# A gated-memory attention in front of a mixture of experts: the attention reordered as a pipeline by chunks

## The diff under test

The four `iteration(u)` become `step(k)` over chunks, for k from -4 to 24. In step k TensorE turns the outputs of chunk k - 2 back to rows, makes the scores of chunk k - 1 and the key values of k - 2, transposes the inputs of chunk k and the decay of chunk k + 4, and makes the outputs and key rows of k - 1 and the phases of k + 4. ACT, DVE and POOL follow the same steps; the elementwise work of one unit, which takes whole-unit instructions, is dealt out to the three steps of a unit. The arrays of product, root, sine and cosine become two; those of turned q and k become one. q and k are loaded by chunk, and m_out's late copy and the expert weights at other points of the order. In the outputs, the products with the mask go over the two halves of heads (`r`) inside the loop over pairs (`g`), so that consecutive matmuls write alternate halves of the PSUM partitions. The work itself stays as it was.

```diff
-        a2_flat, th_flat = [cols(take(NW), NW) for _ in range(2)]
+        th_flat, q_flat, k_flat = [cols(take(NW), NW) for _ in range(3)]
+        v_sb = [cols(take(ND), ND).rearrange("p (i h d) -> p i h d", i=K, h=H) for _ in range(2)]
+        m2_f, w1_f, sn_f, cs_f = [[None, None] for _ in range(4)]
+        m2_f[1], w1_f[1], sn_f[1] = [cols(take(NW), NW) for _ in range(3)]
+        half_way = top[0]
...
-        qt, kt = [], []
...
+        qt, kt = [[unit_cols(cols(take(NW), NW)) for _ in range(2)] for _ in range(2)]
...
+        AHEAD = 4
+        PICKED = 9
...
-            def load_qk(n):
+            def load_qk(k):
+                n, i = divmod(k, K)
                 if n:
-                    sp.wait_ge(q_done, K * n)
-                    sp.wait_ge(k_done, K * n)
-                for dst, src in ((qp, q), (kp, k)):
-                    for i in range(K):
-                        sp.dma_start(dst[:, i, :, 0:D], unit_of(src, n)[:, i]).then_inc(qk_loaded, 16)
+                    sp.wait_ge(q_done, k - K + 1)
+                    sp.wait_ge(k_done, k - K + 1)
+                for dst, src in ((qp, q), (kp, k_in)):
+                    sp.dma_start(dst[:, i, :, 0:D], unit_of(src, n)[:, i]).then_inc(qk_loaded[i], 16)
 
             def load_v(u):
...
+            def step(k):
+                n, i = divmod(k, K)
+                p = n + 2
+                if i == 1 and k >= PICKED + 1 and (k - PICKED - 1) % C == 0:
+                    tag_rows((k - PICKED - 1) // C)
+                if i == 2 and k >= PICKED + 2 and (k - PICKED - 2) % C == 0:
+                    scatter_rows((k - PICKED - 2) // C, 0, K)
+                if i == 0 and 0 <= n < U:
+                    for x in range(K):
+                        root_prod(n, x)
+                if i == 0 and k >= PICKED + 3 and (k - PICKED - 3) % C == 0:
+                    scatter_rows((k - PICKED - 3) // C, K, C)
+                if 0 <= k < K * U:
+                    turn_q(n, i)
+                if i == 0 and 0 < p < U:
+                    add_squares(p)
+                if i == 1 and 0 < p < U:
+                    ratio_seed(p)
+                if i == 2 and 0 <= p < U:
+                    sum_angles(p)
 
...
+            pool.wait_ge(w_split[0], 1)
+            nc.gpsimd.tensor_tensor(w1_ring[1][:, 0], stage[0], w1_ring[0][:, 0].bitcast(fp32), ALU.subtract
+                                    ).then_inc(w_split[0], 1)
...
             def whole_turns(n, i):
                 k0 = chunk_at(n, i)
                 act.wait_ge(phase_done, k0 + 1)
+                if n >= 2:
+                    act.wait_ge(qt_done, chunk_at(n - 2, i) + 1)
+                    act.wait_ge(kt_done, chunk_at(n - 2, i) + 1)
+                S.activation(sn[n % 2][:, i], by_pair(psum[:, PH_BANK, :]), ACT.Identity, bias=ROUND).then_inc(whole_done, 1)
+
+            def seed_inv_log(n):
+                act.wait_ge(scan_done, K * (n + 1))
+                if n >= 2:
+                    act.wait_ge(kt_done, K * (n - 1))
+                    act.wait_ge(prod_done, K * (n - 1))
+                S.activation(w1_f[n % 2], m2_f[n % 2], ACT.Ln, scale=4.0).then_inc(isq_done, 1)
+
+            def seed_inv(n):
+                act.wait_ge(isq_done, 3 * n + 1)
+                S.activation(w1_f[n % 2], w1_f[n % 2], ACT.Exp, scale=-0.5).then_inc(isq_done, 1)
+                act.wait_ge(isq_done, 3 * n + 2)
 ...
+            def step(k):
+                n, i = divmod(k, K)
+                m, p, a = n + 1, n + 2, k + AHEAD
+                if 0 < a <= K * U:
+                    whole_turns(*divmod(a - 1, K))
+                if k >= 2:
+                    rows_out(k - 2)
+                if i == 0:
+                    if 0 <= n < U:
+                        sines(n)
+                        cosines(n)
+                    if n < U:
+                        logs()
+                    if 0 < p < U:
+                        squares(p)
+                if i == 1 and 0 < p < U:
+                    seed(p)
+                    damp(p)
+                if i == 2:
+                    if 0 <= m < U:
+                        seed_inv(m)
+                        trig()
+                    if 0 < p < U:
+                        angle(p)
+                if k == -1:
+                    fold_rows(0, fold_out)
+                if k == K * U:
+                    act.wait_ge(q_done, K * U)
                     act.wait_ge(phase_done, K * U)
                     upper_first(0)
...
             def turn_k(n, i):
                 k0 = chunk_at(n, i)
                 if i == 0:
                     dve.wait_ge(sin_done, n + 1)
                     dve.wait_ge(cos_done, n + 1)
-                if n >= 2:
-                    dve.wait_ge(y_done, chunk_at(n - 2, i) + 1)
+                if n:
+                    dve.wait_ge(y_done, k0 - K + 1)
+                    dve.wait_ge(ktt_done, 2 * states_before(k0 - K + 1))
                 src = by_pair(psum[:, K_BANK, :])
-                V.tensor_tensor(kt[n % 2][0][:, i], src, cs[:, i], ALU.mult)
-                V.tensor_tensor(kt[n % 2][1][:, i], src, sn[:, i], ALU.mult).then_inc(kt_done, 1)
+                V.tensor_tensor(kt[0][:, i], src, cs[n % 2][:, i], ALU.mult)
+                V.tensor_tensor(kt[1][:, i], src, sn[n % 2][:, i], ALU.mult).then_inc(kt_done, 1)
...
+            def step(k):
+                n, i = divmod(k, K)
+                m, p, a = n + 1, n + 2, k + AHEAD
+                if 0 < a <= K * U:
+                    turn(*divmod(a - 1, K))
+                    if (a - 1) % K == K - 1:
+                        ends((a - 1) // K)
+                if i == 2 and k >= PICKED + 2 and (k - PICKED - 2) % C == 0:
+                    weigh((k - PICKED - 2) // C)
+                if i == 2 and 0 < p < U:
+                    ratio(p)
+                if k == -1:
+                    fold_cols(0, m3t_early)
+                    fold_cols(1, m3t_early)
+                if 1 <= k <= K * U:
+                    mask(k - 1)
+                if k >= 2 and (k - 2) % C < C - 1:
+                    state(k - 2)
+                if 0 <= k < K * U:
+                    weigh_inputs(n, i)
+                    turn_k(n, i)
+                if i == 1 and k >= PICKED + 1 and (k - PICKED - 1) % C == 0:
+                    place((k - PICKED - 1) // C)
+                if 0 <= a < K * U:
+                    scan(*divmod(a, K))
+                if i == 0 and k >= PICKED and (k - PICKED) % C == 0:
+                    pick((k - PICKED) // C)
+                if i == 1 and 0 < p < U:
+                    unit_check(p)
+                    clip(p)
+                if i == 2 and 0 <= m < U:
+                    inverse(m)
+                if k == 0:
+                    clear_y()
+                if k == K * U - 2:
                     judge()
                     dve.wait_ge(okay_sum, 1)
                     V.tensor_scalar(bad, psum[:, RANK_BANK, OKAY_COL:OKAY_COL + 1], P * FL - 0.5, None, ALU.is_lt).then_inc(bad_ready, 1)
...
             def inputs_t(n, i):
                 k0 = chunk_at(n, i)
-                if i == 0:
-                    pe.wait_ge(qk_loaded, (n + 1) * 16 * 2 * K)
+                pe.wait_ge(qk_loaded[i], (n + 1) * 16 * 2)
                 if k0:
                     pe.wait_ge(kt_done, k0)
-                pe.wait_ge(ktt_copied, 2 * keys_before(n, i))
...
             def key_rows(k0):
                 u, i = divmod(k0, K)
-                pe.wait_ge(kt_done, k0 + 1)
-                pe.wait_ge(qm_done, min(K * U, inputs_before(k0)))
-                pe.wait_ge(kt_done, min(K * U, inputs_before(k0)))
+                pe.wait_ge(qm_done, min(K * U, k0 + 2))
+                pe.wait_ge(kt_done, min(K * U, k0 + 2))
...
-                for r in range(2):
-                    pe.wait_ge(att_masked, 2 * k0 + r + 1)
-                    for g in range(HP):
+                for g in range(HP):
+                    for r in range(2):
+                        if g == 0:
+                            pe.wait_ge(att_masked, 2 * k0 + r + 1)
                         last = mm(psum[HB * r:HB * r + D, Y_BANK, g * P:(g + 1) * P], v_sb[u % 2][:, i, 2 * g + r, :],
                                   att[:, k0 % 2, HP * r + g, :], start=(g == 0), stop=(c == 0), skip_group_check=True)
...
+            def step(k):
+                n, i = divmod(k, K)
+                a = k + AHEAD
+                if k >= 2:
+                    rows_t(k - 2)
+                if 1 <= k <= K * U:
+                    scores(k - 1)
+                if k >= 2 and (k - 2) % C < C - 1:
+                    key_values(k - 2)
+                if k >= PICKED + 1 and (k - PICKED - 1) % C == 0:
+                    pe.wait_ge(turn_done, min(K * U, a))
+                    rank_rows((k - PICKED - 1) // C, rank_done, hot_done)
+                if k == -1:
+                    fold_t(0, m3_early)
+                    fold_t(1, m3_early)
+                    fold(0, m3t_early, mo_early)
```

(83 more changed lines are left out.)

323 lines of the change are left out of this document (77 added, 246 removed).

## What the kernel has to compute

```python
# q, k, v, a_re, a_im: (4, 8, 768, 48)
mag = sqrt(a_re^2 + a_im^2);  scale = min(mag, 0.999) / (mag + 1e-6)
a_re_n, a_im_n = a_re * scale, a_im * scale
for t in range(768):                                  # S is 48 x 48 for each batch and head
    S_re, S_im = ar*S_re - ai*S_im + k[t] v[t]^T,  ar*S_im + ai*S_re     # ar, ai: row t of a_re_n, a_im_n
    y[t] = q[t] . S_re
x = y as 3072 rows of 384
x = gate * relu(x @ w1[e]) @ w2[e]                    # e: expert with the largest x @ w_gate, 8 experts, 1024 wide
out = ((x @ m1) * (x @ m2)) @ m3 @ m_out
```

## Baseline

| | |
|---|---|
| median of 3 runs | 1079.65 us (1076.02 to 1081.0) |
| profiled execution, its own time | 1073.14 us |
| its span in the profile | 1071.4 us |
| PE busy, matmul | 959.4 us (90%) |
| DVE / ACT / POOL busy | 413.2 / 413.5 / 375.5 us |
| attention | from about 24 us to about 412 us of the span |
| chain that ended last | PE 75%, DVE 9%, POOL 5%, ACT 5%, issue 5% |

### One profiled run, no edit

The page is one execution under the profiler, slowest core; times in us unless marked ns, Lnnn a source line. Parts: engine busy times, 40 slices in busy tenths (PEclk is TensorE's granted clock), DMA queues, the critical chain, the costliest instruction groups (busy, mean ns, idle before and its releaser), DMA issues.

```text
span 1071.4 us, 17935 instructions
## 1 busy us (share of the span) xinstructions
PE 959.4 (90%) x6799; PEld 851.3 (79%) x6799; DVE 413.2 (39%) x701; ACT 413.5 (39%) x622; POOL 375.5 (35%) x230
## 2 busy tenths in 40 slices
PE   1688996977888787998999999999899999999996
PEld 1577885876887675687999999999788989898986
DVE  3667776657565524024222222222231222222130
ACT  6686874755574232233222222222231222222221
POOL 6536344463453342077257364770001001010101
PEclk9899997988889787999999999999999999999999
DMA  8552351432307133562353345340110101000000
GB/s 203 102 119 52 63 112 32 103 90 45 67 24 207 63 122 123 203 210 90 104 163 97 104 156 163 115 146 31 45 38 23 45 15 45 15 23 8 30 1 30
DMA packets 160150, 91.80 MB, mean 86 GB/s; under 512 B 128576, under 2 KB 152896, under 8 KB 160064
## 3 DMA queue, kind: packets, MB, share of 16 engines
q1 hardware_dynamic: 147344, 67.81, 23.4%
q10 hardware_dynamic: 9648, 13.30, 3.9%
q0 software_dynamic: 3072, 9.49, 2.3%
HBM read 71.77 MB, written 18.81 MB: 85 GB/s over the span
## 4 chain that ended last, share of the span: by engine, by line
PE 75%; DVE 9%; POOL 5%; ACT 5%; issue 5%; DMA 1%; SPq 1%; ACTq 0%; POOLq 0%; DVEq 0%
PE psum L1898 18%; PE psum L1835 12%; PE psum L1857 12%; PE psum L1910 9%; PE psum L400 7%; PE psum L1711 4%; PE psum L1649 3%; PE psum L1666 2%; PE psum L1674 2%; PE psum L1685 2%; PE psum L1580 1%; PE psum L1582 1%; POOL arena L653 1%; POOL arena L664 1%; POOL arena L665 1%
## 5 line engine op out<-in xcount | busy, mean ns | idle before, releaser
L1898 PE MATMUL psum<-x2t,ring 128*128 128x512 f32 x864 | 197.1, 389 | 0.0
L1898 PEld LDWEIGHTS psum<-x2t,ring 128*128 128x128 f32 x864 | 162.1, 188 | 33.4
L400 PE MATMUL psum<-arena 128*128 128x128 f32 x925 | 131.2, 284 | 35.6 <-DVE arena L1116 21.2
L400 PEld LDWEIGHTS psum<-arena 128*128 128x128 f32 x925 | 109.7, 146 | 50.3 <-issue 28.2
L1835 PE MATMUL psum<-ring,f_xt 128*128 x558 | 137.2, 400 | 4.4 <-DVE f_xt L1489 4.4
L1857 PE MATMUL psum<-ring,f_ht 128*128 x744 | 137.1, 339 | 2.0 <-DVE f_ht L1495 2.0
L778 POOL DMA_INDIRECT out_dram<-arena x24 | 23.1, 962 | 319.4 <-ACT arena L1095 315.9
L1857 PEld LDWEIGHTS psum<-ring,f_ht 128*128 128x128 f32 x744 | 128.1, 188 | 2.4 <-issue 2.3
L1835 PEld LDWEIGHTS psum<-ring,f_xt 128*128 128x128 f32 x558 | 103.7, 190 | 26.0 <-issue 4.9
L1530 DVE TENSOR_TENSOR ab_f<-psum,a_sb 128x512 f32<-128x512 f32 x48 | 33.2, 692 | 204.6 <-ACT a_sb L1085 204.6
L1910 PE MATMUL psum<-wfold_half,ab 128*128 128x384 f32 x576 | 102.8, 336 | 0.0
(11 more groups left out here) (178 smaller groups left out, 1362.4 us busy)
## 6 DMA issues: line engine op xcount, KB each, us to landing
stage<-in_moe_w_dram SPq DMA_DIRECT2D x16, 1536.0 KB, 7.1
y_dense<-arena ACTq DMA_DIRECT2D x31, 194.0 KB, 2.5
arena<-x_by_expert ACTq DMA_DIRECT2D x28, 194.0 KB, 2.5
arena<-y_dense SPq DMA_DIRECT2D x24, 194.0 KB, 3.5
arena<-in_a_re_dram SPq DMA_DIRECT2D x24, 192.0 KB
arena<-in_a_im_dram SPq DMA_DIRECT2D x24, 192.0 KB
arena<-in_q_dram SPq DMA_DIRECT2D x24, 192.0 KB
arena<-in_k_dram SPq DMA_DIRECT2D x24, 192.0 KB
```

The costliest lines, as they stand in the source:

```text
L400: return nc.tensor.transpose(psum[:, bank, c0:c0 + P], src, ident)
L1898: last = mm(psum[:, bank + j % 2, :], m_half[m][x][:, kc, j * P:(j + 1) * P], x2t[y][:, kc, :], start=(kc == 0 and x + y == 0), stop=(kc = ...
```

## Expected

The order of work, with TensorE's waits and the half clock behind them, was taken to bound the attention. Clock 6, waits 4 and alternate halves 2 us per two units gave 48 us over eight units: 1032 us, between 1004 and 1060.

## Measured

New time over old: 0.9397, so faster.

| | before | after |
|---|---|---|
| median | 1077.84 us (1073.36 to 1081.0, 4 runs) | 1012.77 us (1009.37 to 1015.03, 4 runs) |
| ratio | | 0.9397, 95% interval 0.9348 to 0.9445 |
| profiled span | 1071.4 us | 1013.3 us |
| TensorE busy | 959.4 us (90%) | 924.8 us (91%) |
| VectorE busy | 413.2 us | 439.8 us |

A forecast was written before the change was run, and what follows sets the result against it.

The forecast's parts named there:

- What bounds the attention: In the attention: no engine is full; the order makes TensorE sit in waits and run at half clock behind them.
- Where the half clock costs: TensorE, 261.45 to about 284 us: lower clock level; full clock up to about 11 us shorter, 6 credited for two units.
- the 5.77 us wait: TensorE's longest wait in the attention, for the expert pick, which the old order has between scores and outputs.
- The wait for the pick: TensorE's wait for the expert pick, 5.77 us; with smaller waits, 4 us credited for two units.
- The sum: Attention: 12 us of 94 for two units, 6 us a unit, 48 us over eight units.
- the wait term: TensorE's waits in the attention: of the 5.77 us one and the smaller ones, 4 us credited for two units.
- Alternate halves: Masked product: 61 ns a record instead of 97, 3.4 us saved over six chunks, 2 of it on the path.
- A floor near 38 us a unit: Attention units: VectorE is busy 31 us of each 47, so its own waits would set the pace near 38 us.
- The way to a slower kernel: Attention transposes tied to VectorE by single turned q, k and shared PSUM banks: 2.5 us more a chunk, about 1090 us.

## Looking back

### Why the prediction was right

- **What bounds the attention: right.** The kernel takes 1012.77 us where 1032 was forecast, from 1077.84. The prediction said that no engine is full there, that the order of the work makes TensorE wait, and that it runs at half clock behind its waits. In the stretch from the first scores to the late fold TensorE was idle for 64.4 us of 354.0 before and 35.1 of 286.0 after, and its mean granted clock rose from 0.88 to 0.98. With 45 matmuls of constants added into the old order's waits for the expert pick, the kernel became faster, 1070.61 against 1077.48 us: idleness can cost beyond its own length. That links wait and clock; how much of the whole gain is clock was not measured by itself.

- **Where the half clock costs: partly wrong.** The prediction took the stretch from the end of the 5.77 us wait to about 284 us as all at half clock and put scores of 3.79 us, 19 us behind that wait, down to it. The granted clock there is 0.50 up to 267 us, 0.84 to 277 us, and 0.50 again behind later waits of about 1 us. With the added matmuls that wait was 1.75 us, the scores still took 3.79 and the unit 54.0 us instead of 54.3. The gain came in another unit, 48.3 to 44.5 us, which then stayed at full clock. So for the stretch that it priced, up to 11 us with 6 credited, a clock of 0.77 instead of 0.66 alone gave nothing back.

- **The main cause: the decay prepared four chunks ahead.** With three chunks ahead, in the same chunk order and the same doubled arrays, the kernel took 1051.64 us, and 1048.11 us when ScalarE's copy of the outputs was also put ahead of its chain; with four it takes 1012.77. So 35 to 39 of the 65 us hang on the fourth chunk. In the old order the scores of two chunks stood between TensorE's transposes of a chunk's decay and those of its q and k, in the new one those of four. The fourth chunk brings VectorE's last scan of a unit one step forward, so that ScalarE's logarithm can stand at that step's end, behind its copies (scan to 220.36 us, logarithm from 220.80), and exponential and square follow with no idle time before them. With three, ScalarE sat idle for 9.71 us before the logarithm, and TensorE waited 32.9 us in eight waits for the copy behind logarithm, exponential, square and table load. With the copy first that became 5.0 us and the time fell by 3.5 only: TensorE waited 15.9 us for the key copies behind the chain instead, and VectorE went on waiting for the square, 21.4 us in eight waits, of which the kernel with four ahead shows none. The other work that the smaller distance forces was moved with it (absolute value, arctangent, clipping), so the 35 us are the worth of the distance with what hangs on it. What is left, 1077 to 1048 us, is what the order by chunks and the rest of the change bring with only three ahead. Two places for the chain were tried at three; a third might do better. The doubling alone was not tried: with single arrays at four ahead, the rounding of a phase would wait for turned q of its own step, which needs a sine that ScalarE makes only after it.

- **The wait for the pick: right as a cost, wrong as the leading one.** The prediction named it as the longest wait. Moving only the pick in the old order gave 1061.08 us, 16 us of the 65. Putting it just ahead of the mask in the new order gave 1015.4 us, no clear difference, and the rank product waited 1.0 us there, against 5.8 in the old order. In the old order moving the pick also took it out of GpSimd's way, which had made this pick 2.9 us longer; the two were not separated. Nor is the pick free in the new order: a unit with the rank product and scatters takes 40.1 us, its neighbours about 34. Mending a second single place in the old order as well, GpSimd's angle sums behind its scatters, a wait of 4.20 us in each of two units, gave 1059.75 us: the wait went over to a copy of ScalarE. A list of waits does not add up to a gain where each wait hides another.

- **The sum: too small, 48 us where 65 were measured.** It credited 12 us for two units: 6 of clock, 4 of waits, 2 of alternate halves. From first scores to late fold 68.0 us went, 17.0 for two units. Idle time fell by 29.3 us, 7.3 for two: the wait term, with 4, is the most undersized one. Busy time fell by 38.8 us, of which about 7.3 are the alternate halves and 31.5 the clock, 7.9 for two units against 6. The credits were worked out from one of the longest stretches of two units, 94.2 us, and taken for all; two units take 88.5 us on average. Against this stood a loss that was not foreseen: the first scores come 8.3 us later. From 24 us to them TensorE is idle for 14.8 us instead of 9.6 and busy for 3.2 us more. It waits 5.99 us for VectorE's copies of m3 there, against 3.09 before, 5.8 us for a rounded phase against 1.7, and 2.95 us for turned q just ahead of the first scores, while a 4.0 us wait for turned k is gone. Without this loss the forecast would have been further off; that it came as near as it did is in part luck.

- **Alternate halves: right in pace, wrong in where it goes.** The masked product was to take 61 ns a record and took 67 (1.08 us over 16), from 97. The prediction put 2 of 3.4 us for two units on the path, 8 us in all. With the halves put back the new kernel took 1014.92 against 1012.77 us, within the scatter: TensorE was busy 7 us longer and idle that much less. The 2 us that this term has in the sum were paid nowhere.

- **A floor near 38 us a unit: wrong.** It was read from VectorE's busy 33.2 us in 50. Units ran at 27.8 to 40.1 us, 35.7 on average (the 27.8 has hardly any preparation left in it), with VectorE busy for 236.6 of 285.9 us, 83%, about 20 of them longer operations beside GpSimd. A busy share within waits says where the next limit is, not at which time it bites.

- **The way to a slower kernel: there, but small.** The prediction's strongest case against itself was that the single turned q and k and the shared PSUM banks would cost a round trip of 2.5 us in each chunk. Between the transposes of a chunk and the turned keys TensorE makes the outputs, which covers most of it. Its key rows wait 8.3 us for VectorE's turned k in the whole attention, in ten waits of 0.5 to 1.4 us, against 5.4 us in four before: about 0.35 us a chunk.

### What to carry to other kernels

When engines are tied by a written order, try a chain of elementwise work one step further ahead than the order demands, and check with the distance cut by one: here that one step was worth 35 us, with what had to move with it, more than any single wait in the list. Before summing waits from a profile, ask of each whether another engine stands just behind it; mended one by one they moved on (two waits of 4.2 us gave nothing that can be told), while an order with slack took up the same late pick at no clear cost. Look at the length of the stretch around a mended wait, and not only at its clock: 18 added matmuls raised the clock behind one wait from 0.66 to 0.77 and left its unit as long as it was, nine at another took 3.8 us off. TensorE time saved where VectorE or a round trip sets the step turns into idle time (7 us here).

### What the runs showed of the hardware

VectorE's busy time in the attention rose from 216.0 to 236.6 us though its work stayed. Two groups rose by as much; what the others gained and lost, up to about 3 us each, cancels. In the kernel before (line, operation, shapes, count, busy us, mean ns, idle before):

```profile
L1150 DVE SCALAR_TENSOR_TENSOR arena<-arena 128x1536 f32<-128x1536 f32 x7 | 12.3, 1758 | 0.2
...
L1116 DVE SCALAR_TENSOR_TENSOR arena<-arena 128x1152 f32<-128x1152 f32 x6 | 8.2, 1358 | 0.2
```

In the kernel after, the same two:

```profile
L1114 DVE SCALAR_TENSOR_TENSOR arena<-arena 128x1152 f32<-128x1152 f32 x6 | 22.1, 3678 | 0.2
L1149 DVE SCALAR_TENSOR_TENSOR arena<-arena 128x1536 f32<-128x1536 f32 x7 | 19.0, 2715 | 0.2
```

That is 13.9 and 6.7 us, together 20.6 us. Both read two arrays in SBUF, and both now meet GpSimd, whose sums of angles beside the second went from about 1.27 us each to 2.7 to 2.8. The smallest case is in VectorE's and GpSimd's timelines of the kernel after:

```profile
245.27 2.67 DVE L1229 TENSOR_TENSOR arena<-arena 128x48 f32<-128x48 f32 x1
```

```profile
245.24 2.63 POOL L632 TENSOR_TENSOR arena<-arena 128x1152 f32<-128x1152 f32 x1
```

An operation on 48 columns, 0.21 us when GpSimd was quiet (in the old order with the pick moved), took 2.67 us and ended with GpSimd's. VectorE's turned k, which reads one operand from PSUM, kept its mean of 681 ns in both kernels. The Trainium skill, "SBUF — State Buffer", section "Who interferes with whom", says that a VectorE instruction with two SBUF inputs and a GpSimd instruction that reads SBUF share a read interface, and that the second to issue is blocked until the first ends. This trace agrees, with the numbers above. It reaches TensorE. VectorE's timeline has one of the long operations ahead of the mask that starts at 265.44 us, with no idle time between them:

```profile
259.38 3.68 DVE L1114 SCALAR_TENSOR_TENSOR arena<-arena 128x1152 f32<-128x1152 f32 x1
```

TensorE waits for that mask:

```profile
266.27 2.45 PE L1641 MATMUL psum<-arena 128*48 128x128 f32 x16 [2.49 <-DVE arena L1182]
```

The operation is 2.3 us longer than in the kernel before, nearly the whole of this wait. TensorE's waits for the mask are the largest entry of its list in the kernel after, 10.5 us in seven. That moving this operation out of GpSimd's way would gain time is argued from the traces; no run shows it.

The other finding is that of the added matmuls: 45 of them made the kernel 6.9 us faster. The unit that gained, 3.8 us in the profile, has nine of them, and TensorE's granted clock stayed at 1.00 behind them, where it had been between 0.63 and 0.83. In one of the two units with 18 each the clock rose from 0.66 to 0.77, and both kept their length within 0.3 us.
